# A second MLP layer by Strassen products: seven half-size products for eight, ScalarE's leaky activation as the gate

### Which function is being tuned?

```python
def _moe_ref(x, w_a, w_b, w_out):
    a = x @ w_a
    b = x @ w_b
    return (a * b @ w_out)

def _moe2_ref(x, w_in, w_out):
    h = x @ w_in
    g = np.maximum(0.01 * h, h)
    return (g @ w_out)
```

### What was edited?

The second layer's `x @ w_in` is done for two hidden tiles at once, in a Strassen form (Winograd's variant). The hidden tiles of a pair are two blocks of rows of the product, the two chunks of 256 tokens are two blocks of columns, and the sum over the 320 features is split into halves of 160. Seven products of 256 columns with four matmuls each (three with all 128 rows, and one that holds the remaining 32 features' three terms stacked in 96 rows) take the place of eight. Some products add to a bank that already holds another; five sums per pair on VectorE and two copies on ScalarE put the blocks together. The leaky gate is two ScalarE activations with slope 0.01, one that writes the rounded high part and one in place; VectorE subtracts for the low part. The sums of operands are made on GpSimd and split by GpSimd, ScalarE and VectorE for the first pairs and token groups (during first-layer tiles 36 to 45), by GpSimd alone for the other weight pairs and the last token group. The first layer's result is written as plain fp32 and moved by DMA into the operands' layout. Output pieces of the pair before stand between the products. Of the diff, constants, index helpers, DMA issues and the copies of the first layer's result are left out here:

```diff
+NPAIR = NT2 // 2
+SLOPE = 0.01
+NM = 7
+A11, A12, S3, A22, S1, S2, S4 = range(NM)
+B11, T1, B21, B22, T3, T2, T4 = range(NM)
+PRODUCTS = {1: (A11, B11), 2: (A12, B21), 3: (S4, B22), 4: (A22, T4), 5: (S1, T1), 6: (S2, T2), 7: (S3, T3)}
...
+SHARED_AT = {36: ("w", 0), 37: ("x", 0), 39: ("x", 1), 41: ("w", 1), 43: ("w", 2), 45: ("w", 3)}
+SHARED = 4
+MADE = [*SHARED_AT.values(), *(("w", p) for p in range(SHARED, NPAIR)), ("x", N2 - 1)]
...
-            def w2_split(j):
-                n = NT1 + j
-                pool.wait_ge(raw_in[j % NT1], 16 * (n // NT1 + 1))
-                high, low = w2_slot(j)
-                nc.gpsimd.tensor_scalar(high, w2_raw(j), 1.0, 1.0, ALU.mult, ALU.mult).then_inc(w_high, 1)
-                pool.wait_ge(w_high, n + 1)
-                nc.gpsimd.tensor_tensor(low, w2_raw(j), high.bitcast(F32), ALU.subtract).then_inc(w_ready, 1)
+            def sums(what):
+                kind, n = what
+                if kind == "w":
+                    pool.wait_ge(w2_in[n], 2 * 16)
+                    buf, size = pair_f[n], P
+                    terms = ((S1, S3, A22, ALU.add), (S3, A11, S3, ALU.subtract), (S2, S1, A11, ALU.subtract),
+                             (S4, A12, S2, ALU.subtract))
+                else:
+                    pool.wait_ge(ops_in[n], 9 * 16)
+                    buf, size = ops_f[n % 2], CT
+                    terms = ((T3, B22, T1, ALU.subtract), (T1, T1, B11, ALU.subtract), (T2, B22, T1, ALU.subtract),
+                             (T4, B21, T2, ALU.subtract))
+                both = buf[:, 0:2 * NM * size].rearrange("p (k n) -> p k n", k=2)
+                for k, (out, x, y, op) in enumerate(terms):
+                    if k:
+                        pool.wait_ge(summed, 4 * MADE.index(what) + k)
+                    a, b, c = (both[:, :, i * size:(i + 1) * size] for i in (out, x, y))
+                    nc.gpsimd.tensor_tensor(a, b, c, op).then_inc(summed, 1)
+            def finish(what):
+                high, low, _, _, whole = parts(what)
+                pool.wait_ge(rest_split, MADE.index(what) + 1)
+                nc.gpsimd.tensor_scalar(high, whole, 1.0, 1.0, ALU.mult, ALU.mult).then_inc(full_rounded, 1)
+                pool.wait_ge(full_rounded, MADE.index(what) + 1)
+                nc.gpsimd.tensor_tensor(low, whole, high.bitcast(F32), ALU.subtract).then_inc(full_split, 1)
+            def prepare(what):
+                sums(what)
+                _, _, mixed, rest, _ = parts(what)
+                pool.wait_ge(summed, 4 * MADE.index(what) + 4)
+                nc.gpsimd.tensor_scalar(mixed, rest, 1.0, 1.0, ALU.mult, ALU.mult).then_inc(rest_rounded, 1)
+                pool.wait_ge(rest_rounded, MADE.index(what) + 1)
+                rows = low_rows(what)
+                nc.gpsimd.tensor_tensor(mixed[rows], rest[rows], mixed[rows].bitcast(F32),
+                                        ALU.subtract).then_inc(rest_split, 1)
+                finish(what)
...
-            for j in range(NT2):
-                w2_split(j)
+            sums(("w", 0))
+            sums(("x", 0))
+            finish(("w", 0))
+            sums(("x", 1))
+            finish(("x", 0))
+            sums(("w", 1))
+            finish(("x", 1))
+            sums(("w", 2))
+            finish(("w", 1))
+            sums(("w", 3))
+            finish(("w", 2))
+            finish(("w", 3))
+            for p in range(SHARED, NPAIR):
+                prepare(("w", p))
+                prepare_out(p)
+            prepare(("x", 2))
...
+            def copy_m1(n):
+                act.wait_ge(m_done[1], n + 1)
+                if n:
+                    act.wait_ge(c21_done, n)
+                act.activation(m1_copy[:], banks[:, M1_BANK, 0:CT], ACT.Identity).then_inc(m1_copied, 1)
+            def copy_m5(n):
+                act.wait_ge(m_done[5], n + 1)
+                if n:
+                    act.wait_ge(c22_done, n)
+                act.activation(m5_copy[:], banks[:, M5_BANK, 0:CT], ACT.Identity).then_inc(m5_copied, 1)
+            def hidden_high2(k):
+                if k % 2:
+                    act.wait_ge(c22_done, k // 2 + 1)
+                else:
+                    act.wait_ge(c12_done, k // 2 + 1)
+                act.wait_ge(p2_done, outputs_before(k))
+                act.activation(hh[:, k % 3], banks[:, h_bank(k), :], ACT.Prelu, alpha=SLOPE).then_inc(high2_done, 1)
+            def gate2(k):
+                h = banks[:, h_bank(k), :]
+                act.wait_ge(high2_done, k + 1)
+                act.activation(h, h, ACT.Prelu, alpha=SLOPE).then_inc(gate2_done, 1)
...
+            for n in range(N2 * NPAIR):
+                if n:
+                    hidden_high2(2 * n - 1)
+                copy_m1(n)
+                if n:
+                    gate2(2 * n - 1)
+                copy_m5(n)
+                if n == 1:
+                    copy_x1(Tile(TILES1 - 1))
+                elif n > 1 and n % NPAIR == 1:
+                    copy_outputs(n // NPAIR - 1)
+                hidden_high2(2 * n)
+                gate2(2 * n)
+            hidden_high2(2 * N2 * NPAIR - 1)
+            gate2(2 * N2 * NPAIR - 1)
...
+            def first_sum(n):
+                dve.wait_ge(m1_copied, n + 1)
+                dve.wait_ge(m_done[6], n + 1)
+                if n:
+                    dve.wait_ge(c12_done, n)
+                nc.vector.tensor_tensor(m16[:], banks[:, M6_BANK[n % 2], 0:CT], m1_copy[:], ALU.add).then_inc(m16_done, 1)
+            def sum_c12(n):
+                dve.wait_ge(m16_done, n + 1)
+                dve.wait_ge(m_done[2], n + 1)
+                dve.wait_ge(m_done[3], n + 1)
+                nc.vector.tensor_tensor(banks[:, M1_BANK, CT:TG], banks[:, M5_BANK, 0:CT], m16[:],
+                                        ALU.add).then_inc(c12_done, 1)
+            def second_sum(n):
+                dve.wait_ge(c12_done, n + 1)
+                dve.wait_ge(m_done[7], n + 1)
+                nc.vector.tensor_tensor(banks[:, M5_BANK, 0:CT], banks[:, M6_BANK[n % 2], 0:CT], m1_copy[:],
+                                        ALU.add).then_inc(m167_done, 1)
+            def sum_c21(n):
+                dve.wait_ge(m_done[4], n + 1)
+                c21 = banks[:, M6_BANK[n % 2], 0:CT]
+                nc.vector.tensor_tensor(c21, c21, m1_copy[:], ALU.add).then_inc(c21_done, 1)
+            def sum_c22(n):
+                dve.wait_ge(m167_done, n + 1)
+                dve.wait_ge(m5_copied, n + 1)
+                nc.vector.tensor_tensor(banks[:, M6_BANK[n % 2], CT:TG], banks[:, M5_BANK, 0:CT], m5_copy[:],
+                                        ALU.add).then_inc(c22_done, 1)
+            def hidden_low2(k):
+                dve.wait_ge(gate2_done, k + 1)
+                dve.wait_ge(p2_done, outputs_before(k))
+                nc.vector.tensor_tensor(hl[:, k % 3], banks[:, h_bank(k), :], hh[:, k % 3].bitcast(F32),
+                                        ALU.subtract).then_inc(low2_done, 1)
...
+            for n in range(N2 * NPAIR):
+                first_sum(n)
+                if n:
+                    hidden_low2(2 * n - 1)
+                if n > 1 and n % NPAIR == 1:
+                    copy_outputs(n // NPAIR - 1)
+                sum_c12(n)
+                second_sum(n)
+                if n == 1:
+                    add_x1(Tile(TILES1 - 1))
+                hidden_low2(2 * n)
+                sum_c21(n)
+                sum_c22(n)
+            hidden_low2(2 * N2 * NPAIR - 1)
...
+            def product(m, n):
+                g, p = divmod(n, NPAIR)
+                if m == 1:
+                    pe.wait_ge(full_split, max(MADE.index(("x", g)), MADE.index(("w", p)) if g == 0 else 0) + 1)
+                    if n:
+                        pe.wait_ge(low2_done, 2 * n - 1)
+                    else:
+                        pe.wait_ge(copy_done, TILES1)
+                elif m == 6:
+                    if n >= 2:
+                        pe.wait_ge(low2_done, 2 * n - 2)
+                    elif n == 1:
+                        pe.wait_ge(low_done, TILES1)
+                elif m == 5:
+                    if n:
+                        pe.wait_ge(c22_done, n)
+                elif m == 2:
+                    pe.wait_ge(m1_copied, n + 1)
+                elif m == 3:
+                    pe.wait_ge(m5_copied, n + 1)
+                elif m == 7:
+                    pe.wait_ge(m16_done, n + 1)
+                else:
+                    pe.wait_ge(m167_done, n + 1)
+                bank = {1: M1_BANK, 2: M1_BANK, 3: M5_BANK, 5: M5_BANK}.get(m, M6_BANK[n % 2])
+                a, b = PRODUCTS[m]
+                first = m in (1, 5, 6)
+                for k, (pa, pb) in enumerate(((0, 0), (1, 0), (0, 1), (2, 2))):
+                    ins = nc.tensor.matmul(banks[:, bank, 0:CT], operand(pair_r[p], P, pa, a),
+                                           operand(ops_r[g % 2], CT, pb, b), start=(first and k == 0),
```

(157 more changed lines are left out.)

145 lines of the change are left out of this document (84 added, 61 removed).

### Where does the old version spend its time?

How to read it: one execution, slowest core, us unless ns; L and a number is a source line. 1 busy time by engine, 2 the same in 40 slices (tenths; PEclk the granted TensorE clock), 3 DMA queues, 4 the chain that set the end, 5 groups by cost and what they waited for, 6 DMA issues and landing times.

```text
span 433.8 us, 7404 instructions
## 1 busy us (share of the span) xinstructions
PE 426.6 (98%) x2943; PEld 376.9 (87%) x2943; DVE 197.7 (46%) x353; ACT 172.6 (40%) x353; POOL 105.9 (24%) x87
## 2 busy tenths in 40 slices
PE   7899999999999999999999999999999999999997
PEld 6699999999888878888888888999999999999996
DVE  5643757666274446425222226333343333433333
ACT  5677574643552632224222225333333333333332
POOL 1897933140140120069444420000000000000000
PEclk9999999999999999999999999999999999999999
DMA  6989226262070210060111110000010000010001
GB/s 182 379 330 370 109 89 239 72 258 71 0 256 3 70 63 2 1 233 2 66 68 66 66 35 0 2 0 2 0 63 0 2 0 2 20 42 0 2 1 60
DMA packets 11396, 34.97 MB, mean 81 GB/s; under 512 B 1354, under 2 KB 3338, under 8 KB 10082
## 3 DMA queue, kind: packets, MB, share of 16 engines
q1 hardware_dynamic: 10750, 33.34, 21.4%
q10 hardware_dynamic: 612, 1.16, 0.9%
HBM read 32.41 MB, written 2.05 MB: 79 GB/s over the span
## 4 chain that ended last, share of the span: by engine, by line
PE 92%; DMA 4%; ACT 1%; DVE 1%; issue 1%; SPq 0%; ACTq 0%; DVEq 0%
PE banks L1069 49%; PE banks L1107 19%; PE banks L1093 15%; PE banks L934 3%; PE banks L971 2%; DMA w_raw<-w 2%; DMA qk_buf<-qk 2%; PE banks L960 1%; PE banks L980 1%; DMA a_scratch<-a_cum 1%; PE banks L990 1%; PE banks L946 1%; ACT weights L551 0%; ACT y_transposed L569 0%; ACT hidden_high L643 0%
## 5 line engine op out<-in xcount | busy, mean ns | idle before, releaser
L1069 PE MATMUL banks<-x_parts,w_slots 128*128 128x512 f32 (+1 forms) x984 | 196.0, 350 | 0.4 <-ACT a_copy L636 0.3
L1069 PEld LDWEIGHTS banks<-x_parts,w_slots 128*128 128x128 f32 x984 | 158.7, 189 | 23.1 <-issue 0.8
L636 ACT ACTIVATE a_copy<-banks 128x512 f32<-128x512 f32 (+1 forms) x96 | 52.2, 543 | 132.4 <-PE banks L1069 132.2
L643 ACT ACTIVATE hidden_high<-banks 128x512 fp32r<-128x512 f32 (+1 forms) x96 | 52.3, 545 | 101.3 <-DVE banks L848 64.4
L857 DVE TENSOR_TENSOR hidden_low<-banks,hidden_high 128x512 fp32r<-128x512 f32 (+1 forms) x96 | 60.0, 625 | 62.3 <-ACT hidden_high L643 60.0
L848 DVE TENSOR_TENSOR banks<-banks,a_copy 128x256 f32<-128x256 f32 (+1 forms) x48 | 27.0, 563 | 85.4 <-PE banks L1069 78.0
L850 DVE SCALAR_TENSOR_TENSOR banks<-banks,a_copy 128x512 f32<-128x512 f32 x48 | 33.6, 699 | 69.8 <-ACT a_copy L636 69.8
L1093 PE MATMUL banks<-hidden_high,w_slots 128*128 128x256 f32 (+1 forms) x240 | 64.7, 343 | 0.0
L1107 PE MATMUL banks<-w_slots,hidden_high 128*128 128x320 f32 x216 | 47.8, 308 | 0.0
L1093 PE MATMUL banks<-hidden_low,w_slots 128*128 128x256 f32 (+1 forms) x144 | 47.4, 336 | 0.0
L1093 PEld LDWEIGHTS banks<-hidden_high,w_slots 128*128 128x128 f32 x240 | 41.3, 190 | 5.3 <-issue 0.6
(11 more groups left out here) (109 smaller groups left out, 336.0 us busy)
## 6 DMA issues: line engine op xcount, KB each, us to landing
w_raw<-w SPq DMA_DIRECT2D x12, 576.0 KB, 6.4
qk_buf<-qk SPq DMA_DIRECT2D x5, 1024.0 KB, 9.2
weights<-a_scratch SPq DMA_DIRECT2D x5, 1024.0 KB, 7.8
w_raw<-w SPq DMA_DIRECT2D x9, 352.0 KB, 2.7
w_raw_extra<-w SPq DMA_DIRECT2D x7, 352.0 KB, 5.6
tok_buf<-tok SPq DMA_DIRECT2D x6, 320.0 KB, 4.7
tok_buf<-tok SPq DMA_DIRECT2D x5, 336.0 KB, 3.1
o_gate<-og SPq DMA_DIRECT2D x5, 320.0 KB, 2.8
```

Source lines behind the costliest of these rows:

```text
L636: act.activation(acp[:, 0:t.size], banks[:, t.bank if t.layer else 0, 0:t.size], ACT.Identity).then_inc(copy_done, 1)
L643: act.activation(hh[:, t.n % 3, 0:t.size], banks[:, t.bank, 0:t.size], ACT.Identity).then_inc(high_done, 1)
L1069: ins = nc.tensor.matmul(banks[:, bank, 0:t.size], w, xs[:, xi, t.cols], start=(n == 0), stop=(n == len(terms) - 1))
```

### How fast was the old version?

| | |
|---|---|
| median time | 435.13 us |
| profiled execution: time, span | 435.54 us, 433.8 us |
| TensorE matmul busy (PE) | 426.6 us, 98% |
| VectorE busy (DVE) | 197.7 us, 46% |
| ScalarE busy (ACT) | 172.6 us, 40% |
| GpSimd busy (POOL) | 105.9 us, 24% |
| granted TensorE clock | 1.00 throughout |
| first second-layer matmul at | 254.7 us |
| from 300 to 400 us: PE, DVE, ACT busy | 100.0, 40.5, 34.8 us |
| weight split on GpSimd, 704 elements a row: rounding, subtraction | 0.78 us, 1.71 us |
| the same subtraction, 1088 elements a row | 2.53 us |

### What was predicted before the run?

The prediction took the matrix engine (TensorE) to bound the second layer. From 435.1 us it took 7.2 for narrower products and added 2.9 of costs, giving 430.8 us, 428.6 to 435.6 in 8 of 10 cases.

### Did it help?

The edit cost 2.0% of the run time.

The kernel takes 444.1 us (median of four runs, 443.21 to 444.68) against 435.15 us before (434.75 to 435.55): the ratio is 1.0204, with a 95% interval of 1.0184 to 1.0223. It became slower by 9 us, where 430.8 us was forecast. The profiled execution took 443.21 us, its span is 441.4 us.

What follows compares the result with a forecast made beforehand.

Steps and rivals of the forecast that it cites:

- 24 pairs at 0.30 us less each: Second layer on TensorE: a pair of token tiles falls from 7.18 to 6.88 us, 24 times, giving back 7.2 us.
- 2.9 us given back: Costs set against the 7.2 us gain: output copies at group changes, last first-layer copies, longer tail, small waits.
- starts early enough to stay ahead by about 8 us: GpSimd needs 11 to 12 us for each of the last four weight pairs, slower than use, but stays ahead.
- tight chain: Second-layer pair: product 2 waits 1.9 us for sums, leaky pass and copy of product 1; holds by about 0.2 us.
- copies at the group changes: Output copies at two second-layer group changes now come before the first output piece, costing 0.7 us each.
- the tail: A longer stretch behind the last product of the second layer, costing 0.5 us.
- the last first-layer copies: The last copies of first-layer results fall among the second layer's sums, costing 0.5 us.
- small waits in the tight chain: Small waits for the copy of product 1 and the steps before it in second-layer pairs, some 0.5 us.
- The way to the other side: A late second sum or ScalarE pass makes the copy miss by 0.4 us per pair, costing 9.6 us; slower overall 0.13.

### Why was the prediction wrong?

The forecast was 430.8 us, by the term "24 pairs at 0.30 us less each" and 2.9 us given back; 444.1 us came.

**The main cause.** The preparation of the second layer's operands, placed between the first layer's last tiles, stopped TensorE there: the second layer starts at 266.7 us instead of 254.7. Nearly all of it, 10.8 us, arises at one tile, in two parts. At tile 39 ScalarE waits 7.06 us, in order, for GpSimd's sums of the second token group, and the copy of tile 40 stands behind that wait; TensorE idles 3.58 us. Then VectorE's subtraction of the same operands takes 5.84 us, because GpSimd is in a subtraction of its own, and tile 40's gate stands behind it; TensorE idles 3.74 us. After each gap eight matmuls run at about half clock (granted 0.53 and 0.57). Before that, between tiles 38 and 39, the same thing costs a further 1.6 us: VectorE's subtraction for the first token group takes 3.22 us beside GpSimd's, and TensorE idles 1.28 us for the addition behind it. With the steps at later tiles and VectorE's subtractions in them left out, the kernel took 430.09 us with its second layer unchanged. Of the 14.0 us between it and the changed kernel 12.4 are the stops named here (10.8 and 1.6); it beats the kernel before by 5 us.

**The failed step.** The forecast asked of the preparation only whether GpSimd stays ahead of the second layer ("starts early enough to stay ahead by about 8 us"). That was true: the last weight pair was ready 9.3 us before its first product, and still 5.2 us before it in the run whose second layer starts at 253.6 us; TensorE never waits for split operands. But the sum had no term for the first layer. The prepared data pass through ScalarE and VectorE, whose instructions run in order between the copy and the gate of tiles that TensorE needs; there the question is whether GpSimd's sums are ready when the step's turn comes. They were 7 us late. Nor did the sum allow for GpSimd holding up VectorE's subtraction, which took 5.84 us where about 1.9 us is its own work.

**The two parts, apart.** With the second token group's step two tiles later, where its sums are ready, the weight steps one tile later, and nothing else changed, the kernel took 438.08 us; there the weight step's subtraction ran beside GpSimd's and TensorE waited 3.09 us for it. With GpSimd's long subtractions cut into seven pieces and ScalarE's wait kept, it took 437.28 us. Each takes away 6 to 7 us of the 14.0. The two changes were not tried together.

**Where the wait comes from.** The data of the second token group went out at 206.37 us, behind VectorE's blocked 3.2 us subtraction for the first group and the addition after it, and then by nine DMA issues one after the other, 6 us of the queue's time. Without that subtraction GpSimd's sums began at 210.7 us instead of 213.9. How much fewer issues would give was not tried. That GpSimd is full is shown by two runs: with the second group's step moved to GpSimd the wait at tile 39 vanished, and ScalarE waited 11.09 us at tile 41; the kernel took 446.72 us. With the subtraction alone moved there it was 446.4 us.

**The clock.** Useless matmuls in the two waits kept the granted clock at 1.00 and gave 441.36 us, so the half clock is 1.9 us (profiled executions) to 2.7 us (medians) of the loss.

**What was right.** A pair of tiles takes 6.88 us, as reckoned from 0.12 us a narrow matmul and 0.147 us an output matmul. The tight chain (product 4, two sums, the leaky pass, the copy of product 1) holds in steady pairs: the waits on that copy sum to 0.2 us, all in the second pair. The 2.9 us for copies at the group changes, the tail and the last first-layer copies came out at 2.8 (7.2 less the measured 4.4), in part by luck. The pairs at the two group changes took 7.52 and 7.61 us, 1.4 us more together, as forecast; the second pair, with the last first-layer copies, took 8.0, which is 1.1 more against 0.5 forecast; and the 0.5 us set aside for small waits in the tight chain did not come in steady pairs. The way to the other side that was named, a late copy chain at 440 us, is not what happened; the kernel became slower by a way that was not on the list.

### What carries over to other kernels?

When work for a later stage is shared out to engines that also serve the running stage, price it where it stands in each engine's order: when its input is ready, what stands behind it, and how much slack that has. Here the slack was 1.5 us: 3.6 us of other matmuls between a tile's second product and the next one's, less 2.1 us for gate, high and low part. Steps placed one or two tiles later gave 6 us. Where VectorE must subtract between SBUF buffers while GpSimd works, keep GpSimd's instructions short if GpSimd has time to spare: seven pieces cost it more than one instruction.

### What did the runs show of the hardware?

- A VectorE subtraction with both inputs in SBUF stands still while one GpSimd subtraction runs. Its end is GpSimd's end plus its own work: the 32-row form of 1792 elements took 5.84, 3.22 and 2.27 us beside GpSimd subtractions that ended 3.96, 1.34 and 0.40 us after its start, which leaves 1.87 or 1.88 us each time; the 640-element form took 4.55 us beside one that ended 3.87 us after its start, which leaves 0.68, and 0.82 us alone. No run has the 1792-element form alone. A GpSimd rounding does the same: a 32-row subtraction of 896 elements took 1.59 us beside one that ended 0.65 us after its start, which leaves 0.94, and 1.08 us alone. VectorE's instructions with an input in PSUM (the gate and the low part, 0.70 and 0.69 us) keep their length beside GpSimd. The Trainium skill, page "SBUF — State Buffer", section "Who interferes with whom", says the same: a VectorE instruction with two SBUF inputs contends with a GpSimd instruction that reads SBUF, and the second to issue is blocked until the first ends. The traces here agree, with the numbers above.
- GpSimd is held up in turn: a 1792-element subtraction that was issued 0.86 us before the end of one of VectorE's took 4.75 us, against 3.99 to 4.08, and a rounding issued 0.06 us after the start of VectorE's 0.82 us subtraction took 1.57 us, against 0.94. Seven pieces took 6.65 us beside VectorE's subtraction, where one of the same total took 3.99 us; but part of that is the cutting itself: for the weights, seven pieces took 2.98 us with no such subtraction beside them and 4.42 us with two, where one instruction took 2.12.
- After an idle stretch of 3.6 us the granted clock was 0.53 over the next eight matmuls, which took 3.65 us where eight at full clock take about 1.8; after one of 1.28 us it stayed at 1.00, and so it did in the run with 14 and 22 filling matmuls.
- The leaky activation brought no table load: both kernels have two, each 1.3 us, at the start.
